# Three changes around the opening of a fused attention and mixture-of-experts kernel: w_in moves into the first expert's slot, the rest of x stays in PSUM, and the first choice of tokens is reordered

## The diff under test

- w_in is no longer loaded and split in the first stage. Its 16 tiles are loaded after the weights of the first expert, in a rotation of three over the three rows of the buffer `o_rows` (which is not yet in use then), and split one a step in slot 0, from step 2 on. Slot 0 is written out ahead of the loop for this, and the loop runs slots 1 to 6.
- The rest of x (x minus its high part) is written back into the same PSUM bank, where ScalarE and VectorE read it, and not into a tile in SBUF; the copy `x_T` is now made before it, not after.
- In VectorE's iteration the order is: masks, logits, state, low part (before: masks, low part, state, logits).
- First choice: the one-hot matrices of slot 0 are made from f16 operands with the tile index innermost and a table `iota_first`; the indices are made before, not after, the first expert is closed; seven matmuls fill the wait for the rows, not four.

```diff
         x_out = [sb_early(f"x_out{r}", [P, DM]) for r in range(2)]
         x_parts = [[sb_early(f"x_part{r}{z}", [P, KT, P], BF16) for z in "hml"] for r in range(2)]
-        x_rest = sb_early("x_rest", [P, DM])[:, :]
         w_gate_hm = sb_early("w_gate_hm", [P, KT, 2 * E], BF16)
         w_gate_l = sb_early("w_gate_l", [P, KT, E], BF16)
         w_gate_rest = sb_early("w_gate_rest", [P, KT, E])
         w_gate_sb = sb_early("w_gate_sb", [P, KT, E])
-        w_in_raw = [sb_early(f"w_in_raw{r}", [P, KT, P]) for r in range(2)]
         early.close()
 
 
...
         yT = [sb(f"yT{z}", [P, KT, CAP], F32R) for z in "hl"]
         xg = sb("xg", [P, TB, DM])
         o_rows = sb("o_rows", [P, TB, DM])
+        w_in_raw = [o_rows[:, t, :] for t in range(TB)]
         h_neg = [sb(f"h_neg{r}", [P, CAP]) for r in range(2)]
         h_pos = [sb(f"h_pos{r}", [P, CAP]) for r in range(2)]
...
         row_in = sb("row_in", [P, TILES])
         payload = sb("payload", [P, TILES, TB], F16)
         onehot = [sb(f"onehot{r}", [P, TPG, P], F16) for r in range(2)]
+        onehot_first = [o[:, :, :].rearrange("p t q -> p (t q)").rearrange("p (q t) -> p q t", t=TPG) for o in onehot]
+        iota_first = o_rows[:, 0, 0:P * TPG // 2].bitcast(F16).rearrange("p (q t) -> p q t", t=TPG)
+        row_h = sb("row_h", [P, TILES], F16)
         idx_f = sb("idx_f", [P, TB])
...
 
             def load_w_in(f):
 
-                wait(sp, win_lo, f - 1)
-                sp.dma_start(w_in_raw[f % 2].rearrange("p k f -> p (k f)"), w_in[f]).then_inc(win_ld[f % 2], 16)
+                wait(sp, win_lo, f - TB + 1)
+                then_plain(sp)
+                sp.dma_start(w_in_raw[f % TB], w_in[f]).then_inc(win_ld[f % TB], 16)
 
             for n in range(TILES):
...
                 if n == 0:
                     sp.dma_start(cst[:, :], consts[:, 0:n_const]).then_inc(c_ld, 16)
                     sp.dma_start(w_gate_sb[:, :, :], w_gate.rearrange("(k p) e -> p k e", p=P)).then_inc(gate_ld, 16)
-                if feature_tile(n) is not None:
-                    load_w_in(feature_tile(n))
             for f in range(N2):
                 sp.dma_start(w_out_raw[:, f, :], w_out[f * P:f * P + P, :]).then_inc(wres_ld, 16)
...
 
             sp.wait_ge(lg_done, TILES)
             load_expert(0)
+            for f in range(N2):
+                load_w_in(f)
             with sp.Fori(0, E - 1) as j:
                 sp.wait_ge(wa_lo, j * N1 + N1)
                 sp.wait_ge(wb_lo, j * STEPS + N1)
...
 
                 pe.wait_ge(kv_ld[n % 3], 16 * (n // 3 + 1))
                 pe.wait_ge(masked, 2 * (n + 1))
-                wait(pe, xt_sb, n - 1)
+                wait(pe, xt_l, n - 1)
...
             def index_group(s, g):
                 pe.wait_ge(payload_ok, s + 1)
                 pe.wait_ge(onehot_ok, s * GROUPS + g + 1)
+                first = isinstance(s, int) and s == 0
                 for t in range(TPG):
-                    last = mm(bank[6][:, 64 + g * TB:64 + g * TB + TB], onehot[g % 2][:, t, :], payload[:, g * TPG + t, :],
+                    which = onehot_first[g % 2][:, :, t] if first else onehot[g % 2][:, t, :]
+                    last = mm(bank[6][:, 64 + g * TB:64 + g * TB + TB], which, payload[:, g * TPG + t, :],
                               start=(t == 0), stop=(t == TPG - 1))
                 last.then_inc(idxp_done, 1)
 
@@ -544,6 +546,8 @@
                     high, low = [part[:, :, (i - N1) * P:(i - N1) * P + P] for part in w_in_s]
                 if i < N1 or i >= STEPS - 2:
                     wait(pe, h_lo, g - 1)
+                if i >= N1 and isinstance(slot, int) and slot == 0:
+                    pe.wait_ge(win_lo, i - N1 + 1)
                 a = xT if i < N1 else yT
                 o = hidden_bank(i)[:, 0:CAP]
...
             bases(0)
             for m in range(GROUPS):
                 index_group(0, m)
-            keep_clock(4)
+            keep_clock(7)
             for j in range(KT):
                 transpose_slot(0, 16 * TB, j)
-            pe.wait_ge(win_lo, N2)
             up(0, 0, 0)
             up(1, 1, 0)
-            with pe.Fori(0, E - 1) as j:
+            slot(0, True)
+            with pe.Fori(1, E - 1) as j:
                 slot(j, True)
             slot(E - 1, False)
 
@@ -656,12 +661,12 @@
             def keep_xT(n):
 
                 wait(act, tr_done, n - 1)
+                copy(x_T[n % 2][:, :], xT_bank(n)[:, :]).then_inc(xt_sb, 1)
+
+            def round_middle(n):
+
                 act.wait_ge(xt_r, n + 1)
-                copy(x_T[n % 2][:, :], xT_bank(n)[:, :]).then_inc(xt_sb, 1)
-
-            def round_middle(n):
-
-                copy(x_parts[n % 2][1].rearrange("p k t -> p (k t)"), x_rest).then_inc(xt_m, 1)
+                copy(x_parts[n % 2][1].rearrange("p k t -> p (k t)"), xT_bank(n)[:, :]).then_inc(xt_m, 1)
 
             def evacuate_x(n):
 
@@ -676,21 +681,19 @@
 
             def split_w_in(f):
 
-                act.wait_ge(win_ld[f % 2], 16 * (f // 2 + 1))
-                copy(w_in_s[0][:, :, f * P:f * P + P], w_in_raw[f % 2][:, :, :]).then_inc(win_hi, 1)
+                act.wait_ge(win_ld[f % TB], 16 * (f // TB + 1))
+                copy(w_in_s[0][:, :, f * P:f * P + P], w_in_raw[f % TB].rearrange("p (k f) -> p k f", k=KT)).then_inc(win_hi, 1)
 
             for n in range(TILES + 1):
                 if n >= 1:
                     round_high(n - 1)
+                    keep_xT(n - 1)
                 if n >= 2:
                     evacuate_x(n - 2)
                 if n >= 1:
-                    keep_xT(n - 1)
                     round_middle(n - 1)
                 if n >= 2:
                     store_x(n - 2)
-                if n < TILES and feature_tile(n) is not None:
-                    split_w_in(feature_tile(n))
             evacuate_x(TILES - 1)
             store_x(TILES - 1)
 
@@ -740,8 +743,11 @@
 
             def slot(j, more):
                 g, elu = j * STEPS, j * N2
+                opening = isinstance(j, int) and j == 0
                 for i in range(2, N1):
                     step(g + i, i, None, j)
+                    if opening:
+                        split_w_in(i - 2)
                 for d in range(KT):
                     if d < KT - 1:
                         act.wait_ge(y_done, j * (KT - 1) + (d + 1))
@@ -750,6 +756,8 @@
                     copy(yT[0][:, d, :], bank[d][:, 0:CAP]).then_inc(y_hi, 1)
                 for i in range(N1, STEPS):
                     step(g + i, i, elu + i - N1, j, more)
+                    if opening and i - 2 < N2:
+                        split_w_in(i - 2)
                 if more:
                     step(g + STEPS, 0, None, j + 1)
                     step(g + STEPS + 1, 1, None, j + 1)
@@ -770,7 +778,8 @@
             act.sem_inc(oa_ev, 2)
             step(0, 0, None, 0)
             step(1, 1, None, 0)
-            with act.Fori(0, E - 1) as j:
+            slot(0, True)
+            with act.Fori(1, E - 1) as j:
                 slot(j, True)
             slot(E - 1, False)
...
             def take_rest(n):
 
                 dve.wait_ge(xt_h, n + 1)
-                wait(dve, xt_l, n)
+                dve.wait_ge(xt_sb, n + 1)
                 high = x_parts[n % 2][0].rearrange("p k t -> p (k t)")
-                vec.tensor_tensor(x_rest, xT_bank(n)[:, :], high, ALU.subtract).then_inc(xt_r, 1)
+                vec.tensor_tensor(xT_bank(n)[:, :], xT_bank(n)[:, :], high, ALU.subtract).then_inc(xt_r, 1)
 
             def take_low(n):
 
                 dve.wait_ge(xt_m, n + 1)
                 _, middle, low = [part[:, :, :].rearrange("p k t -> p (k t)") for part in x_parts[n % 2]]
-                vec.tensor_tensor(low, x_rest, middle, ALU.subtract).then_inc(xt_l, 1)
+                vec.tensor_tensor(low, xT_bank(n)[:, :], middle, ALU.subtract).then_inc(xt_l, 1)
 
             def mask_scores(n):
 
@@ -843,12 +852,12 @@
                     take_rest(n - 1)
                 if n < TILES - 1:
                     mask_scores(n + 1)
+                if n >= 2:
+                    keep_logits(n - 2)
+                if goes_on(n):
+                    next_state(n)
                 if n >= 1:
                     take_low(n - 1)
-                if goes_on(n):
-                    next_state(n)
-                if n >= 2:
-                    keep_logits(n - 2)
                 if n == 0:
                     dve.wait_ge(gate_ld, 16)
...
             vec.memset(free[:, :], 1.0)
+            vec.tensor_copy(iota_first, const("iota").unsqueeze(2).broadcast_to([P, P, TPG]))
             link(vec.tensor_copy(lower_b[:, :], const("lower")))
...
                     dve.wait_ge(idxp_done, s * GROUPS + (g - 1))
                 vec.tensor_tensor(onehot[g % 2][:, :, :], const("iota").unsqueeze(1).broadcast_to([P, TPG, P]),
                                   row_in[:, g * TPG:g * TPG + TPG].unsqueeze(2).broadcast_to([P, TPG, P]),
```

(42 more changed lines are left out.)

## What the kernel has to compute

```python
# 1: linear attention with decay; q, k, v are (4, 8, 768, 64)
for t in range(S):
    state = gamma[None, :, None, None] * state + np.einsum('bhd,bhe->bhde', k[:, :, t], v[:, :, t])
    y[:, :, t] = scale * np.einsum('bhd,bhde->bhe', q[:, :, t], state)
x = y.transpose(0, 2, 1, 3).reshape(3072, 512)

# 2: greedy routing over all (token, expert) logits, 8 experts, 384 tokens each
logits = x @ w_gate                       # (3072, 8)
for idx in np.argsort(-logits.flatten()):
    tok, e = idx // 8, idx % 8
    if assigned[tok] >= 0 or counts[e] >= 384: continue
    assigned[tok] = e; counts[e] += 1
for e in range(8):
    out[assigned == e] = np.maximum(x[assigned == e] @ w1[e], 0.0) @ w2[e]   # 512 -> 1024 -> 512

# 3: a dense block with ELU on the result, 512 -> 2048 -> 512
h = out @ w_in
g = np.where(h > 0.0, h, np.exp(np.minimum(h, 0.0)) - 1.0)
return g @ w_out
```

## The kernel as it stood

| | us |
|---|---|
| time, median of 3 runs (1072.13 to 1075.72) | 1074.28 |
| the profiled execution: time, span | 1074.6, 1072.8 |
| 20 to 60 us: TensorE, VectorE, ScalarE, GpSimd busy, of 40 | 32.86, 29.59, 18.20, 29.80 |
| 20 to 60 us: busy share of the 16 DMA engines, GB/s | 0.85, 268 |
| 140 to 180 us: TensorE, VectorE busy, of 40; granted clock | 15.33, 28.42; 0.57 |
| 360 to 460 us: TensorE, VectorE, ScalarE, GpSimd busy, of 100 | 99.95, 61.46, 50.00, 35.41 |
| one iteration of the first stage: start of the transposes, and of those of the next two | 79.82, 85.81, 91.80 |
| the subtraction into the low part of x where nothing ran beside it (139.90) | 0.69 |
| a w_in tile: its copy on ScalarE, its subtraction on GpSimd | 0.63, 1.27 |

### Profiler output for the unedited kernel

One profiled execution on the slowest core, in us unless ns is written; L12 is line 12 of the kernel. 1 busy time (PEld: TensorE's weight loads), 2 busy tenths in 40 slices (PEclk: granted clock), 3 DMA queues, 4 the chain that ended last, 5 costly groups with the idle time before them and its releaser, 6 DMA issues. The chain is left out here.

```text
span 1072.8 us, 19678 instructions
## 1 busy us (share of the span) xinstructions
PE 1004.5 (94%) x6870; PEld 884.4 (82%) x6870; DVE 650.2 (61%) x1622; ACT 506.3 (47%) x1025; POOL 396.5 (37%) x316
## 2 busy tenths in 40 slices
PE   7888843999999999999999999999999999999996
PEld 5667632988988888889888888888888888899995
DVE  5777767557655765577556755675558556752321
ACT  3444420445543555355536552655255635563653
POOL 5666611223432344134423442243324332434233
PEclk9999975999999999999999999999999999999998
DMA  8887833204100410041003100230014000500000
GB/s 311 278 265 254 298 129 108 79 1 158 30 30 0 156 29 29 0 156 29 29 0 124 61 27 2 83 103 6 23 41 145 0 29 2 184 0 31 1 1 30
DMA packets 32757, 87.53 MB, mean 82 GB/s; under 512 B 3280, under 2 KB 3408, under 8 KB 32720
## 3 DMA queue, kind: packets, MB, share of 16 engines
q1 hardware_dynamic: 25424, 68.16, 18.3%
q0 software_dynamic: 3840, 12.59, 3.6%
q10 hardware_dynamic: 3456, 6.29, 1.5%
HBM read 74.44 MB, written 12.58 MB: 81 GB/s over the span
## 5 line engine op out<-in xcount | busy, mean ns | idle before, releaser
L554 PE MATMUL bank<-sb_yTh,sb_w_in_h 128*128 128x384 f32 x512 | 177.0, 346 | 0.0
L556 PE MATMUL bank<-sb_yTh,sb_w_in_l 128*128 128x384 f32 x512 | 172.2, 336 | 0.0
L1223 POOL TENSOR_TENSOR sb_wb0l<-sb_w_out_raw,sb_wb0h 128x512 fp32r<-128x512 f32 x64 | 89.8, 1403 | 222.6 <-ACT sb_wb0h L648 222.6
L555 PE MATMUL bank<-sb_yTl,sb_w_in_h 128*128 128x384 f32 x512 | 171.8, 335 | 0.0
L1223 POOL TENSOR_TENSOR sb_wb1l<-sb_w_out_raw,sb_wb1h 128x512 fp32r<-128x512 f32 x64 | 87.8, 1372 | 144.1 <-ACT sb_wb1h L648 144.0
L1040 DVE SCALAR_TENSOR_TENSOR bank<-bank,sb_h_pos 128x384 f32<-128x384 f32 x128 | 72.2, 564 | 96.1 <-ACT bank L734 93.5
L730 ACT ACTIVATE sb_h_neg<-bank 128x384 f32<-128x384 f32 x128 | 62.7, 490 | 79.3 <-PE bank L556 78.1
L554 PEld LDWEIGHTS bank<-sb_yTh,sb_w_in_h 128*128 128x128 f32 x512 | 96.3, 188 | 3.3
L555 PEld LDWEIGHTS bank<-sb_yTl,sb_w_in_h 128*128 128x128 f32 x512 | 96.3, 188 | 2.4
L556 PEld LDWEIGHTS bank<-sb_yTh,sb_w_in_l 128*128 128x128 f32 x512 | 96.1, 188 | 0.0
L1223 POOL TENSOR_TENSOR sb_wb1l<-sb_w_raw,sb_wb1h 128x512 fp32r<-128x512 f32 x32 | 41.0, 1283 | 105.6 <-ACT sb_wb1h L648 105.6
(11 more groups left out here) (253 smaller groups left out, 2656.2 us busy)
## 6 DMA issues: line engine op xcount, KB each, us to landing
sb_w_raw<-in_moe_w SPq DMA_DIRECT2D x14, 2048.0 KB, 10.4
sb_qk_in<-in_qk SPq DMA_DIRECT2D x24, 512.0 KB, 6.0
sb_kv_in<-in_kv SPq DMA_DIRECT2D x24, 512.0 KB, 4.1
x_rows<-sb_x_out ACTq DMA_DIRECT2D x24, 256.0 KB, 5.2
sb_w_in_raw<-in_w_in SPq DMA_DIRECT2D x16, 256.0 KB, 4.0
sb_w_out_raw<-in_w_out SPq DMA_DIRECT2D x16, 256.0 KB, 6.5
sb_w_raw<-in_moe_w SPq DMA_DIRECT2D x4, 1024.0 KB, 6.3
sb_tables<-in_consts SPq DMA_DIRECT2D x1, 774.0 KB, 4.9
```

Source lines behind the costliest of these rows:

```text
L554: mm(o, high[:, j, :], a[0][:, j, :], start=(j == 0), stop=False)
L555: mm(o, high[:, j, :], a[1][:, j, :], start=False, stop=False)
L556: last = mm(o, low[:, j, :], a[0][:, j, :], start=False, stop=(j == KT - 1))
L1223: gp.tensor_tensor(wb[i % 2][1][:, :], raw, wb[i % 2][0][:, :].bitcast(F32), ALU.subtract).then_inc(wb_lo, 1)
```

## Measured

New time over old: 0.9882, so faster.

| | us |
|---|---|
| before, in the same comparison | 1073.91 |
| after, median of 4 runs (1060.29 to 1062.27) | 1061.23 |
| ratio, 95% interval | 0.9882, 0.9862 to 0.9903 |
| span of the profiled execution, before and after | 1072.8, 1060.2 |

A forecast was written before the change was run, and what follows sets the result against it. The prediction took the first stage as bound by the cycle through VectorE's late logits, not by TensorE. First stage, first choice and slot 0 summed as 1074.3 - 16 - 4.5 + 1 = 1055 us, range 1047 to 1066.

The forecast's parts named there:

- The main cause of the gain: First stage: TensorE waits 1.15 us an iteration for logits VectorE keeps last, 22.2 us in all; the new order removes it.
- The forecast of 16: First stage: about two thirds to three quarters of the 22 us wait goes, 16 us.
- a discount: First stage: low part beside GpSimd's other work, copies and DMA (0.85 busy) may hold up some iterations, so 16 of 22 us.
- the prediction's way to 1078 us: First stage bound by DMA and PSUM copies keeps its length, ScalarE waits in slot 0: about 1078 us; slower given 0.03.
- The stretch of the low part: First stage, VectorE: the low part of x takes 1.73 us beside GpSimd's w_in subtraction, 0.69 us alone.
- The first choice: Ahead of slot 0: narrower one-hot operands 1 to 1.5 us, earlier indices about 1, fillers about 2; together 4 to 5 us.
- the fillers' keeping the clock up: First choice: seven fillers bridge the wait for the rows, sparing transposes and first matmuls the low clock, about 2 us.
- The price in slot 0: Slot 0: loads behind 2 MB of expert weights may make the first split steps wait, about 1 us given back.
- in which these engines are half idle: Slot 0: a ScalarE copy (0.63 us) and GpSimd subtraction (1.27 us) a step beside half-idle steps of some 4.6 us.

## Afterwards

### Why the prediction was right in its direction and too generous in its size

The forecast of 1055 us in a range of 1047 to 1066 held the measured 1061.23; of the 19.3 us forecast, 12.7 came. The range held it although 8.1 us of the outcome have a cause that the prediction did not have; that the total stayed inside is luck to that extent.

**The main cause of the gain** was named rightly. In the first stage TensorE waited in most iterations for logits that VectorE kept behind the state and the low part of x. With VectorE's order changed alone the longer iterations fell from 5.99 us to 4.80 to 4.95, where TensorE's own work had been put at 4.84, and the kernel took 1053.23 us, not 1074.35. The stage with its end gave 20.85 us in the whole change and 20.42 with the order alone. The forecast of 16 was too small: a discount had been made for iterations held up by copies and by the DMA engines, and from 60 to 100 us TensorE was busy 40.00 us of 40 with the DMA engines at 0.88. The same numbers speak against the prediction's way to 1078 us, a stage bound by the DMA engines.

**That three parts cure the same wait** was not seen. With no w_in work at all the kernel took 1057.48 us, with the rest of x in PSUM alone 1056.08 us, with the order alone 1053.23 us, each against about 1074. They are not to be added: each takes the 1.15 us wait off the same iterations, and after that TensorE's own 4.8 us bind. The stretch of the low part was put down to GpSimd's subtraction; it needs both operands in SBUF too: with one in PSUM it took 0.68 us beside the same subtraction, not 1.73.

**The first choice** was forecast at 4 to 5 us and gave 4.24 from the matmul of its totals to the first ReLU of slot 0. The one-hot matrices and the indices brought the transposes 1.97 us nearer (2 to 2.5 had been forecast), and the transposes and first matmuls took 2.27 us less (2 had been forecast, for the fillers' keeping the clock up). The second is only in part the fillers' work: with four and not seven, in an otherwise equal kernel, the first ReLU came 1.0 us later and the kernel took 0.8 us more, with overlapping ranges. As a part alone on the kernel before the first choice gave 2.9 us.

**The price in slot 0** was mis-sized: 1 us was forecast, for a wait for the loads of the tiles, and 4.35 measured. ScalarE waited for no load from 160 to 290 us; the cost came another way. The step that failed was "in which these engines are half idle". Shares of busy time say nothing of the chain that picks the next expert: from the last digit round it runs over VectorE to a small matmul, the count, that stands in TensorE's order. The work on ScalarE and GpSimd made it late: beside GpSimd's subtraction a copy of three indices took 1.18 us, 0.17 before. TensorE then waited 2.3 us for the count, 0.3 before, and 1.0 us for a one-hot matrix, and the granted clock fell to 0.77 from 220 to 225 us. With GpSimd's subtraction doubled slot 0 grew by 5.0 us and with ScalarE's copy doubled by 2.0, about the same for each microsecond added; with the splits moved away from the steps of that chain it shrank by 1.8.

**The main cause of the missing microseconds** was not in the prediction at all: 8.1 us in the slots behind, whose instructions had not changed. Slot 0 written out ahead of the loop moved VectorE's loop of 309 instructions from 370 to 544 in its program. From then on every jump back left VectorE idle for 2.30 us and TensorE for 1.6. With 82 semaphore increments at the program's head, which move the loop to 626, the changed kernel took 1052.36 and not 1061.23 us; with 46 of them in the kernel before, which move its loop to 416, that one took 1085.34 and not 1074.35 us.

Without this the forecast of 1055 would have been 2.6 us too high, by two errors that in part offset each other: the stage underrated by 5 us, slot 0 by 3.

### What to carry to other kernels

- Code written out ahead of a hardware loop is not free even where its work is: it moves the loop. Compare equal passes of the loop, mark to mark, before and after; if passes whose code is the same grow by a constant, look for an idle time named "issue" at the first instruction of a pass and at the instruction queues, and move the loop by some dozens of cheap instructions.
- Before work is moved to where engines are "half idle", look for the short serial chain that another engine waits for there, and put the work at the steps where that chain is not running.
- When several parts of a change cure the same wait, try each alone. Here the exchange of VectorE's order together with the reordered first choice took 1050.95 us, and the whole change 1061.23.

### What the runs showed of the hardware that was not expected

The jump back of a loop on VectorE is free or costs 2.3 us by where the loop stands in the program. With 309 instructions, starts at 370, 371, 584 and 626 cost nothing, and starts at 416 and 544 did; with these came 8 KB packets on an instruction queue, 43 and 40 in all against 13 to 17. That would fit a memory that holds a few blocks of the program, in which the loop lies in so many blocks or in one more. The starts allow a little working: a loop of 309 instructions touches a block more than it must at a run of neighbouring starts, and with blocks of 256 that run is 52 long, so it can't hold both 416 and 544, wherever the blocks begin. Blocks of 128 would fit, if they begin 40 to 72 instructions beyond the multiples of 128. How many blocks there are, and where they begin, was not measured. The Trainium skill, Runtime: NRT & Kernel Launch, Instruction fetch mechanics, says that a jump to a target which is no longer in the engine's instruction memory waits for a DMA fetch; the 2.30 us of "issue" and the extra packets agree. It gives blocks of 16 KiB, which are 256 instructions; the packets on the queue that changed were of 8 KB, and with the starts above the measurement decides against it. In two of ten executions the moved kernel before did not pay, at 1073.66 and 1074.31 us; that is unexplained.

A subtraction on GpSimd that has started holds a VectorE instruction of the same size back by about 1 us when both of the latter's operands are in SBUF (1.73 for 0.69 us), and not when one is in PSUM (0.68 us). Where the VectorE instruction starts first it takes its 0.69 us, and the one on GpSimd takes 1.54 us for 1.04. Even a copy of three numbers from SBUF to SBUF took 1.18 us for 0.17 beside such a subtraction.
